# Gather, expert additions, x transposes and gate units one tile later, a down part from the middle of the expert stage to its end

## The chip, the cores and the metric

The kernel runs on one core of a Trainium2 chip, as one program that is launched once. The metric is the device time of that launch in microseconds (us), lower is better, as the median of a few runs. TensorE is PE in the profile, VectorE is DVE, ScalarE is ACT, GpSimd is POOL and SyncE is SP.

## The reference

Three layers follow each other, all in float32, with 4 batches of 576 tokens (2304 tokens of width 512):

```python
def _attn_ref(q, k, v):            # q, k, v: (4, 8, 576, 64)
    scores = scale * np.matmul(q, k.transpose(0, 1, 3, 2))
    kth = np.partition(scores, -32, axis=-1)[..., -32:-31]
    scores = np.where(scores >= kth, scores, -1000000000.0)
    attn = softmax(scores)
    return np.matmul(attn, v)

def _moe_ref(x, w_skip, w_gate, w1, w2):   # 8 experts, 512 -> 1024 -> 512
    do_compute = x @ w_skip > 0
    logits = xc @ w_gate                   # xc: the tokens that compute
    e_idx = np.argmax(logits, axis=1)
    y[mask] = gate_w[mask, None] * (np.maximum(xc[mask] @ w1[e], 0) @ w2[e])
    out[do_compute] = xc + y

def _moe2_ref(x, w_gate, w_val, w_out):    # 512 -> 1536 -> 512
    g = x @ w_gate
    return (g * sigmoid(g) * (x @ w_val)) @ w_out
```

## The kernel before

**Chunks and tiles.** The 2304 tokens are four chunks, one for each batch. A chunk's attention is 36 tiles of 128 query rows (`WIN = 36`: 4 head pairs of 9 tiles), numbered n = 36 c + w. The program is written out by hand as a loop over chunks c and tiles w, the same loop on all engines. Beside attention tile w of chunk c stands a piece of the later layers of chunk c - 1 (m = c - 1 in `beside`). After the four attention chunks comes a fifth round, in which only the later layers of the last chunk are left. Below, "chunk 0" to "chunk 3" are values of m, so the later layers of chunk 0 run beside the attention of batch 1, and those of chunk 3 run alone.

**An attention tile.** PE makes the scores of tile n + 4 (L973, L974), ACT copies them to `sc` (L563), DVE finds the 32nd largest value with four MAX8 (L772) and three MATCH_REPLACE8 (L781), ACT makes the exponential (L570), POOL masks it with two operations (L486, L488; the function `mask`), PE transposes the result (L982), ACT copies it (L574), and PE multiplies with the values (L993, L998). DVE's loop is at tile n + 2 when the others are at n; ACT's copy of scores n + 4 waits until POOL has done mask n, since there are four `sc` buffers. Each engine takes its instructions strictly in the order written.

**The pieces beside it, by tile w.** Router at w = 1 (PE L1013, L1020), ranks at 2, slots and the scatter of tokens at 3 and 4. The experts take tiles 6 to 21, two tiles for each of the 8 experts (PE L1061 and L1073), with 4 MB of weights for each expert streamed by SP into a ring of five 1 MB buffers `e`. At `W_LATE = 22` a loop under an `If` handles experts with more than 64 tokens (`late_experts`; PE, ACT and SP all read a count and branch). POOL then gathers the expert outputs from DRAM (`gather`, L515, five indirect DMAs, three and two), after `experts_stored` has waited for their stores, with a count and an `If` of its own:

```python
                if w == W_LATE:
                    gather(m, range(0, 3))
                if w == W_LATE + 1:
                    gather(m, range(3, NT))
```

DVE adds them to x (`add_experts`, L882) at `W_ADD` and `W_X`, PE transposes x (`turn_x`, L1110) at `W_X` and `W_X + 1`, ACT and DVE split it in two parts (L661, L887), and from `W_GATE` on PE runs the 24 gate units (`unit`, L1124 to L1126; 24 matmuls each), with ACT (L668) and DVE (L892, L899) behind each. `units_at` spreads the 24 units over tiles `W_GATE` to 35.

**Down parts.** The last product of chunk m - 1 (in code, m of the chunk before the one whose experts run) is done in 10 parts of 18 matmuls each (`down`, L1140 to L1142, half of it ahead of the tile's transposes and half behind), at the tiles in `DOWN_AT`. Each needs `ah` from ACT (`ahi`, L676) and `al` from POOL (`alo`, L520), which stand at the tiles of `HI_AT`, `alo` one tile later. Every second part ends a row block, which ACT copies (`keep_out`, L682) and SP stores. The first gate unit of a chunk waits until the last of these copies is done (`o_copied`), since bank pD is used by both. Chunk 0 has no down parts beside it. The last chunk's own ten parts come at the very end.

Of the kernel before, what the change touches and what calls it, by code (L numbers as in the profile page):

```python
# [19 lines left out]
NE, FE = 8, 1024  # L20
# [30 lines left out]

W_ROUTE, W_RANKS, W_PLACE, W_TURN, W_EXP = 1, 2, 3, 5, 6
W_LATE = W_EXP + 2 * NE
W_ADD, W_X, W_GATE = W_LATE + 1, W_LATE + 2, W_LATE + 5
DOWN_AT = (2, 3, 4, 5, W_EXP + NE, W_LATE, W_LATE + 1, W_LATE + 2, W_LATE + 3, W_LATE + 4)
HI_AT = (0, 1) + DOWN_AT[:-2]
PAIRS = NE // 2
WO_AT = range(W_EXP, W_EXP + FC, 2)
# [28 lines left out]
def build(nc, qx, kx, vx, w9, w1, w2, wg, wv, wo, cst, tri, out):  # L87
    ctx = ExitStack()
    with ctx:
# [202 lines left out]
        def down_part(w):  # L292
            return DOWN_AT.index(w) if w in DOWN_AT else None

        def split_part(w):
            return HI_AT.index(w) if w in HI_AT else None
# [160 lines left out]
        def _(pool):  # L457
# [32 lines left out]
            def split_rest(s):  # L490
                par = s % 2
                pool.wait_ge(split_hi, s + 1)
                if s < FC:
                    nc.gpsimd.tensor_tensor(wl[par][:, :, :, :], wr[par][:, :, :, :], wh[par][:, :, :, :], ALU.subtract).then_inc(split_lo, 1)
                else:
                    f = 2 * (s - FC)
                    nc.gpsimd.tensor_tensor(wol[:, f:f + 2, :], wor[par][:, :, :], woh[:, f:f + 2, :], ALU.subtract).then_inc(split_lo, 1)

            def scatter(m, ts):

                if 0 in ts:
                    if m == 0:
                        pool.wait_ge(scratch_zeroed, 48)
                    pool.wait_ge(slots_ready, m + 1)
                for t in ts:
                    pool.indirect_dma_start(xs, bass.IndirectOffsetOnAxis(ap=slot[:, t:t + 1], axis=0), xn[:, t, :], None,
                                            bounds_check=SLOTS - 1, oob_is_err=False).then_inc(scattered, 16)

            def gather(m, ts):

                if 0 in ts:
                    pool.wait_ge(scattered, 16 * NT * (m + 1))
                    experts_stored(pool, m, pool_seat)
                for t in ts:
                    pool.indirect_dma_start(yg[t][:, :], None, ys, bass.IndirectOffsetOnAxis(ap=slot[:, t:t + 1], axis=0)).then_inc(gathered[t], 16)  # L515

            def alo(m, k):
                n, t, s = KD * m + k, k // 2, k % 2
                pool.wait_ge(a_hi, n + 1)
                nc.gpsimd.tensor_tensor(al[s][:, :, 0:rows(t)], a32[:, s * HFC:(s + 1) * HFC, t * P:t * P + rows(t)], ah[s][:, :, 0:rows(t)],  # L520
                                        ALU.subtract).then_inc(a_lo, 1)

            def beside(c, w):
                m = c - 1
                if m == 0 and w - 1 in WO_AT:
                    split_rest(FC + WO_AT.index(w - 1))
                if w == W_PLACE:
                    scatter(m, range(0, 2))
                if w == W_PLACE + 1:
                    scatter(m, range(2, NT))  # L530
                if w == W_LATE:
                    gather(m, range(0, 3))
                if w == W_LATE + 1:
                    gather(m, range(3, NT))
                if m and split_part(w - 1) is not None:
                    alo(m - 1, split_part(w - 1))

            for c in range(CH + 1):
                for w in range(WIN):
                    if c < CH:  # L540
                        n = c * WIN + w
                        g, step = n // VT * 2 + 2 + (n % VT > MID), (n - 1) % VT % MID
                        mask(n)
                        if g < HEADS and n % VT and step == 2:
                            q_rest(g)
                            k_rest(g)
                        if n == 2:
                            zero_scratch()
                    if c == 0:
                        if w % 3 == 1:  # L550
                            split_rest(w // 3)
                    else:
                        beside(c, w)
# [693 lines left out]
```

## Time and profile before

| | us |
|---|---|
| median of 3 runs | 1366.05 |
| range of these runs | 1364.19 to 1369.32 |
| the profiled execution, device time | 1363.95 |
| its span, first to last instruction | 1362.1 |
| PE busy in it | 1167.5 (86%) |
| DVE busy | 879.9 (65%) |
| POOL busy | 701.4 (51%) |
| ACT busy | 557.3 (41%) |
| mean granted PE clock | 0.92 |

The profiled execution is 2.1 us below the median of the runs, and its device time is 1.85 us above its span. Busy shares are means over the whole kernel. The five rounds begin (first attention copy, or the router for the last one) near 21, 217, 491, 797 and 1085 us. In the stretches that the text speaks of, tile 22 begins near 365, 647 and 953 us for chunks 0, 1 and 2, and the last expert of chunk 3 ends near 1204 us.

### The profile page before, as it was taken

How to read it: one execution, taken by the hardware profiler on the slowest of the kernel's cores; microseconds unless marked ns; L12 is line 12 of the kernel's file. 1: busy time of each engine (PE TensorE's matmuls, PEld its weight loads, DVE VectorE, ACT ScalarE, POOL GpSimd, SP SyncE). 2: the span in 40 equal slices, each digit the busy share in tenths (PEclk: the TensorE clock that was granted, in tenths of full speed). 3: DMA queues.
4: the chain of work that ended last, by engine and by line, in shares of the span. 5: the costliest groups of instructions: out<-in, count | busy, mean ns of one | idle time of the engine just before them, and what ended most of it. 6: DMA issues, size and time to landing. Idle time of an engine off the chain costs nothing.

```text
span 1362.1 us, 32397 instructions
## 1 busy us (share of the span) xinstructions
PE 1167.5 (86%) x13132; PEld 1006.6 (74%) x13132; DVE 879.9 (65%) x1845; ACT 557.3 (41%) x1116; POOL 701.4 (51%) x459
## 2 busy tenths in 40 slices
PE   5575667699889998999799988999899987789989
PEld 4464556577679986787589976777699866668986
DVE  8999897977697789777376789766768320012210
ACT  5556564465443354554243355545432211111111
POOL 5988885777563258665453358655732240020012
PEclk9867666699989999999899999999899989989989
DMA  5643426399644452999334452996324359934411
GB/s 160 235 140 121 139 97 245 109 385 389 229 137 143 155 184 83 367 339 323 114 134 145 153 183 79 370 343 236 136 97 152 123 180 386 389 125 157 160 58 35
DMA packets 127199, 263.41 MB, mean 193 GB/s; under 512 B 8823, under 2 KB 25591, under 8 KB 126784
## 3 DMA queue, kind: packets, MB, share of 16 engines
q1 hardware_dynamic: 118240, 245.35, 51.3%
q0 software_dynamic: 3520, 11.52, 2.4%
q10 hardware_dynamic: 5280, 4.33, 1.0%
q8 instruction: 111, 1.82, 0.6%
q14 instruction: 48, 0.39, 0.1%
HBM read 233.27 MB, written 31.07 MB: 194 GB/s over the span
## 4 chain that ended last, share of the span: by engine, by line
PE 65%; POOL 11%; issue 9%; DVE 5%; ACT 4%; DMA 4%; ACTq 1%; POOLq 0%; DVEq 0%; SPq 0%
PE pA L1061 9%; PE pC L1073 8%; PE psTU L982 5%; PE psTU L998 4%; POOL sc L486 3%; PE psS L973 3%; PE pD L1140 3%; PE pD L1141 3%; PE pD L1142 3%; POOL ex L488 3%; DMA e<-in_w 3%; PE pA L1124 2%; PE pB L1124 2%; PE psS L974 2%; PE pA L1126 2%
## 5 line engine op out<-in xcount | busy, mean ns | idle before, releaser
L486 POOL TENSOR_SCALAR sc<-sc,m 128x576 f32<-128x576 f32 x144 | 250.8, 1742 | 224.2 <-DVE m L772 164.0
L772 DVE MAX8 m<-wk 128x8 f32<-128x576 f32 x432 | 310.3, 746 | 0.1
L781 DVE MATCH_REPLACE8 wk<-m,wk 128x576 f32<-128x576 f32 x288 | 213.9, 743 | 0.0
L488 POOL TENSOR_TENSOR ex<-sc,ex 128x576 f32<-128x576 f32 x144 | 205.5, 1427 | 12.0
L982 PE MATMUL psTU<-cs,ex 128*128 128x128 f32 x720 | 132.3, 316 | 73.3 <-POOL ex L488 64.0
L520 POOL TENSOR_TENSOR al<-a,ah 128x768 fp32r<-128x768 f32 (+1 forms) x40 | 67.0, 1676 | 216.4 <-ACT ah L676 216.3
L982 PEld LDWEIGHTS psTU<-cs,ex 128*128 128x128 f32 x720 | 101.0, 162 | 95.3 <-POOL ex L488 76.1
L772 DVE MAX8 m<-sc 128x8 f32<-128x576 f32 x144 | 108.7, 755 | 85.4 <-ACT sc L563 84.8
L563 ACT ACTIVATE sc<-psS 128x576 f32<-128x576 f32 x144 | 93.7, 651 | 155.5 <-POOL ex L488 98.5
L574 ACT ACTIVATE pT<-psTU 128x640 f32<-128x640 f32 x144 | 101.7, 706 | 131.1 <-PE psTU L982 130.3
L998 PE MATMUL psTU<-vb,pT 128*64 128x65 f32 x2560 | 114.1, 242 | 36.0 <-ACT pT L574 32.4
L1061 PE MATMUL pA<-xTe,e 128*64 128x64 f32 x4224 | 132.1, 223 | 13.3 <-issue 8.1
L998 PEld LDWEIGHTS psTU<-vb,pT 128*64 128x64 f32 x2560 | 98.6, 153 | 60.6 <-ACT pT L574 37.4
L1061 PEld LDWEIGHTS pA<-xTe,e 128*64 128x64 f32 x4224 | 127.3, 138 | 19.6 <-issue 11.4
L973 PE MATMUL psS<-kh,qs 128*128 128x288 f32 x320 | 119.2, 385 | 23.3 <-issue 11.7
L1073 PE MATMUL pC<-e,hT 128*64 128x256 f32 x1056 | 125.0, 388 | 9.7 <-ACT hT L636 5.7
L882 DVE SCALAR_TENSOR_TENSOR xn<-yg,gate,xn 128x512 f32<-128x512 f32 x20 | 19.2, 966 | 157.3 <-DMA yg<-ys_scratch,slot 157.3
L570 ACT ACTIVATE ex<-sc,ngm 128x576 f32<-128x576 f32 x144 | 111.9, 777 | 13.5 <-ACT ngm L567 0.4
L1073 PEld LDWEIGHTS pC<-e,hT 128*64 128x64 f32 x1056 | 76.4, 139 | 48.3 <-issue 9.7
L1140 PE MATMUL pD<-woh,ah 128*128 128x512 f32 (+1 forms) x216 | 93.7, 434 | 20.3 <-POOL al L520 19.5
L781 DVE MATCH_REPLACE8 wk<-m,sc 128x576 f32<-128x576 f32 x144 | 106.9, 743 | 0.0
L974 PE MATMUL psS<-kl,qs 128*128 128x288 f32 x320 | 102.2, 331 | 2.3 <-issue 2.3
(148 smaller groups left out, 2435.5 us busy)
## 6 DMA issues: line engine op xcount, KB each, us to landing
e<-in_w SPq DMA_DIRECT2D x132, 1024.0 KB, 9.2
wh<-wh_scratch SPq DMA_DIRECT2D x48, 512.0 KB, 3.6
wl<-wl_scratch SPq DMA_DIRECT2D x48, 512.0 KB, 4.6
rq<-in_qx SPq DMA_DIRECT2D x32, 320.0 KB, 4.6
rk<-in_kx SPq DMA_DIRECT2D x32, 288.0 KB, 4.2
wh_scratch<-wh SPq DMA_DIRECT2D x12, 512.0 KB, 2.7
wl_scratch<-wl SPq DMA_DIRECT2D x12, 512.0 KB, 4.1
vb<-in_vx SPq DMA_DIRECT2D x16, 325.0 KB, 3.8
```

Source lines behind the costliest of these rows:

```text
L486: nc.gpsimd.tensor_scalar(sc[n % SB][:, :], sc[n % SB][:, :], m8[n % SB][:, TOPK - 1:TOPK], None, ALU.is_ge).then_inc(mask_ready, 1)
L488: nc.gpsimd.tensor_tensor(ex[n % 2][:, 0:S], sc[n % SB][:, :], ex[n % 2][:, 0:S], ALU.mult).then_inc(probs_ready, 1)
L570: nc.scalar.activation(ex[n % 2][:, 0:S], sc[n % SB][:, :], ACT.Exp, bias=ngm[n % 2][:, :], scale=SCALE).then_inc(exp_ready, 1)
L772: nc.vector.max(m8[n % SB][:, 8 * r:8 * r + 8], (wk[n % 2] if r else sc[n % SB])[:, :]).then_inc(done, 1)
L781: nc.vector.match_replace(out=wk[n % 2][:, :], in_to_replace=m8[n % SB][:, 8 * r:8 * r + 8], in_values=(wk[n % 2] if r else sc[n % SB])[:, ...
L973: nc.tensor.matmul(psS[:, a, 0:S // 2], qs[i][:, col:col + P], kh[i][:, keys], start=i == heads[0], stop=False)
L974: last = nc.tensor.matmul(psS[:, a, 0:S // 2], qs[i][:, col:col + P], kl[i][:, keys], start=False, stop=i == heads[-1])
L982: last = nc.tensor.transpose(psTf[:, c * P:(c + 1) * P], ex[n % 2][:, c * P:(c + 1) * P], ident)
L998: last = nc.tensor.matmul(o[64 * g:64 * g + 64, 0:D + 1], pT[:, c, 64 * g:64 * g + 64], vb[hh][:, c, int(p > MID), :], start=c == 0, stop= ...
L1061: last = nc.tensor.matmul(pA[64 * g:64 * g + 64, f * XS:(f + 1) * XS], weights[:, c, i * P + 64 * g:i * P + 64 * g + 64], xTe[:, c, col:co ...
L1073: last = nc.tensor.matmul(pC[64 * g:64 * g + 64, 0:DM // 2], hT[:, f, :], weights[:, i, g * (DM // 2):(g + 1) * (DM // 2)], start=f == 0, ...
L1140: nc.tensor.matmul(o, hi, woh[:, fc, :], start=fc == 0, stop=False)
```

## The change

`W_ADD`, `W_X` and `W_GATE` go up by one tile (23, 24, 27 become 24, 25, 28), and so do the two gathers on POOL. `DOWN_AT` changes from (2, 3, 4, 5, 14, 22, 23, 24, 25, 26) to (2, 3, 4, 5, 22, 23, 24, 25, 26, 27): part 4 leaves tile 14 and stands at tile 22, and parts 5 to 9 each come one tile later. `HI_AT` follows: `ahi` of parts 6 to 9 moves from tiles 14, 22, 23, 24 to 22, 23, 24, 25, and `alo` from one tile behind these. `units_at` now spreads the 24 units over 8 tiles with three each; before it was 9 tiles, six with three and three with two.

```diff
-W_ADD, W_X, W_GATE = W_LATE + 1, W_LATE + 2, W_LATE + 5
-DOWN_AT = (2, 3, 4, 5, W_EXP + NE, W_LATE, W_LATE + 1, W_LATE + 2, W_LATE + 3, W_LATE + 4)
+W_ADD, W_X, W_GATE = W_LATE + 2, W_LATE + 3, W_LATE + 6
+DOWN_AT = (2, 3, 4, 5, W_LATE, W_LATE + 1, W_LATE + 2, W_LATE + 3, W_LATE + 4, W_LATE + 5)
 HI_AT = (0, 1) + DOWN_AT[:-2]
...
-                if w == W_LATE:
+                if w == W_LATE + 1:
                     gather(m, range(0, 3))
-                if w == W_LATE + 1:
+                if w == W_LATE + 2:
                     gather(m, range(3, NT))
```

POOL's order at tiles 22 to 24 of chunk 1, where L486 and L488 are a tile's mask, L279 to L289 the count and the `If`, L515 the gathers and L520 `al`. Before:

```order
L488 TENSOR_TENSOR ex<-sc,ex 128x576
L279 TENSOR_LOAD tab
L279 ISA x2
L287 COMPARE_AND_BRANCH
L288 ISA
L289 ISA
L287 UNCONDITIONAL_BRANCH
L515 DMA yg<-ys_scratch,slot 128x512 x3
L486 TENSOR_SCALAR sc<-sc,m 128x576
L488 TENSOR_TENSOR ex<-sc,ex 128x576
L515 DMA yg<-ys_scratch,slot 128x512 x2
L520 TENSOR_TENSOR al<-a,ah 128x768
```

And now:

```order
L488 TENSOR_TENSOR ex<-sc,ex 128x576
L486 TENSOR_SCALAR sc<-sc,m 128x576
L488 TENSOR_TENSOR ex<-sc,ex 128x576
L279 TENSOR_LOAD tab
L279 ISA x2
L287 COMPARE_AND_BRANCH
L288 ISA
L289 ISA
L287 UNCONDITIONAL_BRANCH
L515 DMA yg<-ys_scratch,slot 128x512 x3
L520 TENSOR_TENSOR al<-a,ah 128x768
L486 TENSOR_SCALAR sc<-sc,m 128x576
```

The mask of tile 23 now stands ahead of the wait and the three gathers, and one more `al` (that of part 6, which stood at tile 15) stands behind them, ahead of the mask of tile 24.

DVE's order where chunk 0's last units meet the first tile of the next round (th is the gate, a the product; the two L772 are the last two MAX8 of two tiles, and L818 begins the normalisation). Before:

```order
L892 SCALAR_TENSOR_TENSOR th<-th,pA 128x288
L781 MATCH_REPLACE wk<-m,sc 128x576
L781 MATCH_REPLACE wk<-m,wk 128x576
L899 SCALAR_TENSOR_TENSOR a<-th,pB 128x288
L892 SCALAR_TENSOR_TENSOR th<-th,pC 128x288
L772 MAX m<-wk 128x8 x2
L899 SCALAR_TENSOR_TENSOR a<-th,pD 128x288
L781 MATCH_REPLACE wk<-m,wk 128x576
L818 TENSOR_SCALAR rden<-xu 128x5x2
```

And now:

```order
L892 SCALAR_TENSOR_TENSOR th<-th,pC 128x288
L781 MATCH_REPLACE wk<-m,sc 128x576
L781 MATCH_REPLACE wk<-m,wk 128x576
L899 SCALAR_TENSOR_TENSOR a<-th,pD 128x288
L892 SCALAR_TENSOR_TENSOR th<-th,pA 128x288
L772 MAX m<-wk 128x8 x2
L899 SCALAR_TENSOR_TENSOR a<-th,pB 128x288
L892 SCALAR_TENSOR_TENSOR th<-th,pC 128x288
L781 MATCH_REPLACE wk<-m,wk 128x576
L899 SCALAR_TENSOR_TENSOR a<-th,pD 128x288
L818 TENSOR_SCALAR rden<-xu 128x5x2
```

The last unit's gate (the last L892) stood ahead of the pair of MAX8 and now stands behind it, since tile 35 has three units where it had two.

## Rows read from the trace of the kernel before

**Rows 1.** The page, busy time of each engine: us, share of span, instructions.
```profile
PE 1167.5 (86%) x13132; PEld 1006.6 (74%) x13132; DVE 879.9 (65%) x1845; ACT 557.3 (41%) x1116; POOL 701.4 (51%) x459
```

**Rows 2.** Windows, chunk 1: stretch, length; PE, PEld, DVE, ACT, POOL busy; PEclk; DMA share, GB/s.
```profile
584.40:593.20 8.80, 8.80 (x75) 6.72 (x74) 6.48 (x14) 3.33 (x8) 3.54 (x3) 1.00 0.99 345
593.20:601.10 7.90, 7.90 (x168) 6.96 (x169) 3.35 (x7) 3.42 (x7) 0.44 (x1) 1.00 0.87 299
601.10:607.00 5.90, 5.73 (x65) 4.15 (x67) 4.92 (x10) 3.87 (x10) 5.82 (x4) 1.00 1.03 352
```

**Rows 3.** The same view, last expert to first unit, chunks 0 to 3.
```profile
364.80:397.20 32.40, 21.60 (x195) 18.55 (x196) 26.05 (x50) 16.22 (x34) 24.22 (x17) 0.79 0.47 154
647.20:703.90 56.70, 46.51 (x440) 36.30 (x439) 28.48 (x54) 21.27 (x43) 32.01 (x22) 0.94 0.37 126
952.60:994.60 42.00, 37.78 (x276) 30.14 (x275) 28.70 (x54) 19.84 (x39) 32.18 (x22) 0.92 0.33 114
1203.60:1234.80 31.20, 25.90 (x110) 18.38 (x111) 8.51 (x10) 6.18 (x12) 8.65 (x8) 0.89 0.40 132
```

**Rows 4.** Timeline of POOL: start, length, instruction, [idle before <- releaser], chunks 0 to 2.
```profile
365.84 1.06 POOL L515 DMA_INDIRECT yg<-ys_scratch,slot  x1 [2.58 <-issue]
...
641.57 1.41 POOL L488 TENSOR_TENSOR ex<-sc,ex 128x576 f32<-128x576 f32 x1
664.93 1.05 POOL L515 DMA_INDIRECT yg<-ys_scratch,slot  x1 [21.95 <-issue]
...
675.04 1.86 POOL L520 TENSOR_TENSOR al<-a,ah 128x768 fp32r<-128x768 f32 x1
...
956.31 2.28 POOL L486 TENSOR_SCALAR sc<-sc,m 128x576 f32<-128x576 f32 x1
```

**Rows 5.** Timeline of PE behind the late experts, chunks 1 and 2.
```profile
664.21 0.37 PE L973 MATMUL psS<-kh,qs 128*128 128x288 f32 x1 [4.07 <-issue]
...
672.37 1.33 PE L982 MATMUL psTU<-cs,ex 128*128 128x128 f32 x5 [4.01 <-POOL ex L488]
...
960.14 0.58 PE L973 MATMUL psS<-kh,qs 128*128 128x288 f32 x1 [4.22 <-issue]
```

**Rows 6.** Busy time and granted clock around that wait, chunk 1.
```profile
665.40:675.50 10.10, 6.09 (x18) 4.49 (x17) 5.86 (x11) 2.22 (x4) 8.90 (x8) 0.67 0.33 99
```

**Rows 7.** Chunk 0: DVE's first addition, and the stretch ahead of the units.
```profile
370.36 0.75 DVE L882 SCALAR_TENSOR_TENSOR xn<-yg,gate,xn 128x512 f32<-128x512 f32 x1 [7.74 <-DMA yg<-ys_scratch,slot]
...
390.40:397.20 6.80, 5.97 (x59) 5.67 (x60) 6.80 (x15) 2.42 (x5) 3.16 (x2) 1.00 0.48 142
```

**Rows 8.** Busy time, a tile with three units and one with two.
```profile
409.10:420.70 11.60, 11.60 (x103) 11.37 (x103) 7.11 (x16) 3.50 (x9) 3.15 (x2) 1.00 0.52 182
...
468.50:476.80 8.30, 8.30 (x79) 8.07 (x78) 5.12 (x13) 4.23 (x9) 3.92 (x3) 1.00 0.38 126
```

**Rows 9.** The two turns to the next round on PE, and the clock behind the first.
```profile
494.90 1.33 PE L982 MATMUL psTU<-cs,ex 128*128 128x128 f32 x5 [1.58 <-POOL ex L488]
...
801.18 0.76 PE L982 MATMUL psTU<-cs,ex 128*128 128x128 f32 x5 [1.57 <-POOL ex L488]
...
494.90:507.30 12.40, 11.75 (x144) 10.20 (x145) 11.29 (x27) 6.60 (x12) 8.65 (x6) 0.87 1.03 384
```

**Rows 10.** The last chunk: its experts, its part 4, then PE and POOL.
```profile
1120.00:1195.00 75.00, 58.92 (x1024) 46.62 (x1024) 0.00 (x0) 9.01 (x17) 1.81 (x1) 0.95 1.04 383
1156.90:1161.20 4.30, 4.30 (x22) 3.28 (x20) 0.00 (x0) 0.63 (x2) 0.00 (x0) 1.00 1.05 387
...
1216.86 0.80 PE L1140 MATMUL pD<-woh,ah 128*128 128x512 f32 x1 [3.90 <-POOL al L520]
...
1208.89 1.00 POOL L515 DMA_INDIRECT yg<-ys_scratch,slot  x1 [40.46 <-issue]
...
1188.00:1194.00 6.00, 5.16 (x26) 3.24 (x26) 0.00 (x0) 0.60 (x1) 0.00 (x0) 0.50 1.02 373
1217.00:1223.50 6.50, 6.50 (x20) 5.09 (x21) 2.64 (x3) 0.00 (x0) 0.76 (x1) 0.63 0.02 9
```

## The prediction, made before the changed kernel was run

> **What bounds it now.** I read the page's busy times first, then the windows by stretch, then the timelines of the engines where TensorE idles. TensorE is busy for 86% of the span [rows 1], but that is a mean over stages. In the expert tiles it is full: tiles 13 and 14 of chunk 1, which hold half of down part 4 each, take 8.8 and 7.9 us, all of it busy, and an ordinary expert tile takes 5.9 with 5.73 busy [rows 2]. The gate tiles are full too: 11.6 of 11.6 with three units, 8.3 of 8.3 with two [rows 8]. So a unit costs 3.3 and the attention in such a tile 11.6 - 3 x 3.3 = 1.7. Work moved from one full stretch to another gains nothing. Time can only come from idle stretches of TensorE, or from its clock, which falls to its lower level behind them.
>
> The idle lies between the last expert and the first unit [rows 3]: 10.8 us in chunk 0, 10.2 in chunk 1, 4.2 in chunk 2, 5.3 in chunk 3, the last at a granted clock of 0.89. In chunk 1 two waits of this stretch matter here [rows 5]: 4.07 us at the exit of the late experts' loop, with no releaser ("issue"), and 4.01 us in front of the transposes of tile 23, released by POOL's mask. POOL had ended mask 22 at 643.0 and then stood 21.95 us in front of the first gather, until the late expert was stored [rows 4]; mask 23 was queued behind that gather. Chunk 2 has no late expert: its one long wait, 4.22, is again "issue" [rows 5].
>
> **What the change does, part by part.** The listing shows that it does what it says, so that it doesn't is no rival.
>
> *Part 4 from tile 14 to tile 22, the others one tile on.* In chunks 1 and 2 (m; chunk 0 has no down parts) both ends are full stretches. Tiles 13 and 14 lose 8.8 + 7.9 - 2 x 5.9 = 4.9, tile 27 gets the same, and the 24 units cost the same over 8 tiles as over 9. Sum 0, if the expert stage can run faster: its DMA share is 0.99, 0.87 and 1.03 in these tiles [rows 2], so it might become the weights that set the pace. Bounds for the two chunks 0 and +4 (half of 2 x 4.9 given back to the weights); I take 0, because the ordinary tile already keeps 5.9 us at share 1.03.
>
> *Gathers behind mask 23, chunk 1.* Mask 23 now runs in the 21.95 us in which POOL stands still [rows 4], so TensorE finds it ready and the 4.01 goes. With it goes a fall of the clock: the 10.1 us around it have a mean of 0.67, which is 0.33 x 10.1 = 3.3 us lost [rows 6], half ahead of the wait (behind the 4.07, which stays) and half behind it. So -4.0 - 1.7 = -5.7. What is late next: `al` of part 6 comes behind three gathers, at 664.93 + 3 x 1.3 + 1.9 = 670.7, and TensorE, from 664.2 on, needs it after one tile of about 8 us, at 672; mask 24 is ready about 4 us later, when half a down part, 2.2 us, and the scores have passed. It is tight: bounds -5.7 to 0.
>
> *Chunk 2.* No wait on POOL is removed, the 4.22 stays, and TensorE's order beside it is equally full: 0, bounds -1 to +2.
>
> *Chunk 0.* DVE waits 7.74 us for its first gathered tile and is then full up to the units (6.80 of 6.80 in the last stretch) [rows 7]. It now does one attention tile (4.9 us of DVE, rows 2) before that wait, while the gather is issued one mask, some 3.3 us, later: 1.6 gained. But one more tile of pure attention stands ahead of the units; at DVE's pace it takes 4.9, and TensorE has only 1.7 of work for it: 3.2 lost. Against this stand small waits of TensorE that shrink. I take +1.0; bounds -2.2 (the 3.2 is all hidden and the check's 2.58 wait [rows 4] counts in part) and +3.2.
>
> *The turn to the next round, two of them (chunks 0 and 1).* TensorE waits 1.58 and 1.57 for mask 1 of the next round [rows 9], since the last MAX8 of that tile stands behind the gate of unit 23, unit by unit. With three units in tile 35 the MAX8 stands behind unit 22's gate only, and TensorE has one more unit of 3.3 us in between: both waits go, -3.2. Behind the first one the clock is 0.87 over 12.4 us, 0.13 x 12.4 = 1.6 lost; I take 1.2 of it, as other small gaps lie there too. Sum -4.4, bounds -5.5 and 0. The turn to chunk 3's round has no attention behind it: 0.
>
> *The last chunk.* Here the experts run alone and the weights set the pace: DMA share 1.04 over 75 us, TensorE 58.92 busy, so part 4, 4.3 us, is free at tile 14 [rows 10]. At tile 22 it is not: +4.3. Then TensorE waits 3.90 for `al`, which stands behind five gathers; part 6, the next to need one, stands behind three. Two launches of 1.3 less: -2.5. The fall behind this wait, 0.63 over 6.5 us, costs 2.4 and should go. Sum -0.6; the two other gathers delay the next `al` a little, so I take 0. Bounds: -3 (the experts also end earlier) and +7.0 (+4.3, no wait shortened, and one more fall like that at 1188, 0.5 for 6.0 us, 2.7).
>
> **The sum.** 0 - 5.7 + 0 + 1.0 - 4.4 + 0 = -9.1. Against the profiled execution, 1363.95, that is 1354.9. The median stands 2.1 higher, so 1366.05 - 9.1 = 1357.0.
>
> A measurement of this kernel can tell about 0.5%, 6.8 us, from no change.
>
> **A rule on branches.** At the skipped or ended loop TensorE idles 4.07 and 4.22 with nothing released [rows 5], and POOL's `If` stands ahead of its gathers. The Trainium skill (Runtime: NRT & Kernel Launch, Instruction fetch mechanics) says that a taken branch to a target outside the instruction window waits for a fetch. By that, moving the gathers can't remove the 4 us on TensorE, which I keep, and POOL pays its branch between mask 23 and mask 24 instead of under its wait for the stores; this is what rival 4 prices.
>
> **Rivals.**
> 1. *The wait re-forms.* In chunk 1 TensorE waits for `al` 6 or mask 24 as long as it did for mask 23. For: both now stand behind the three gathers; the margins above are 1 to 2 us. Against: POOL has the mask of tile 23 behind it. Then -9.1 + 5.7 = -3.4: 1362.6.
> 2. *The last chunk pays.* The part comes out of its cover and nothing shrinks, +7.0: 1366.05 - 9.1 + 7.0 = 1364.0. For: share 1.04. Against: the 3.90 wait is plainly POOL's queue.
> 3. *More clock comes back.* Chunk 0's stretch has 0.79 over 32.4 us, 6.8 us lost [rows 3]; if its idle shrinks, half may return, and the last experts may end 2.5 earlier: 1357.0 - 3.4 - 2.5 = 1351.1. The Trainium skill (TensorE: Matmul & The Clock Gate, Part 1) says that activity releases the throttle and idleness brings it back. By that rule the gain is larger than the waits alone; the falls in rows 6 and 9 do follow waits.
> 4. *POOL becomes the bound of the gather tile, slower.* In tile 23 POOL has a mask of up to 2.28 + 1.5 = 3.8, the check, 2.6 when unhidden, three launches, 3.9, and `al`, 1.9: 12.2 us, and TensorE a tile of 7.9. Excess 4.3, in each of three chunks (chunk 0 has no `al` but only a small tile): +12.9, and chunk 1's gain is gone: 1366.05 + 12.9 - 4.4 + 1.0 = 1375.6. It decides if POOL's lead over TensorE at tile 23 is below 4.3. Against: TensorE's 4 us of "issue" stand right ahead of tile 23, so POOL has that lead.
>
> **Chances.** Forecast 0.46, rival 1 0.18, rival 2 0.14, rival 3 0.14, rival 4 0.08. Faster by over 0.5% (below 1359.2): nine tenths of the forecast and all of rival 3, rounded up, 0.57. Slower by over 0.5%: rival 4, 0.08. Within: 0.35. The range runs from rival 3 with a margin of 1, 1350.0, to rival 2 with a margin of 1, 1365.0; it leaves out rival 4 and the tails.
>
> **What would show it.** Right: in chunk 1 no wait of PE on POOL near tile 23, the long POOL idle still there but behind two masks, and the clock back sooner; the 4.07 and 4.22 still there; no 1.58 and 1.57 at the turns; chunk 3's first unit as far behind its last expert as now, 31.2 us; tiles 13 and 14 of chunks 1 and 2 at 5.9. Wrong: a PE wait on `al` or `ex` of some us at tile 24, expert tiles longer than 5.9 with PE waiting for `e`, units starting 3 us or more later in chunk 3, or clock falls where there were none.

## The result, and the profile after

The changed kernel takes 1357.85 us (median of 8 runs, 1354.25 to 1362.95), the kernel before 1370.09 in the same comparison (8 runs, 1364.19 to 1373.04). The two medians stand 12.2 us apart, a ratio of 0.9911. The comparison's own estimate, which is not the quotient of the medians and is the one used below, is 0.9932, with a 95% interval of 0.9904 to 0.9959. Two later comparisons of the same pair, each with more runs of the kernel before, gave 0.9906 (0.9874 to 0.9937) and 0.9923 (0.9895 to 0.9951). The forecast was 9.1 us of 1366.05, a ratio of 0.9933. Single runs of one kernel spread by 9 to 17 us within a comparison, as much as the effect or more, so what follows compares ratios over many runs, and stretches of profiles.

The page of the changed kernel, the line that answers to [rows 1], and its busy time by stretch: tiles 13 and 14 of chunk 1, then last expert to first unit for chunks 0 to 3, then the first turn (columns as in [rows 2]).

```profile
PE 1171.8 (86%) x13132; PEld 1009.9 (75%) x13132; DVE 883.8 (65%) x1845; ACT 558.0 (41%) x1116; POOL 700.8 (52%) x459
```

```profile
587.50:594.30 6.80, 6.80 (x67) 4.96 (x68) 4.91 (x10) 3.20 (x8) 3.13 (x2) 1.00 1.01 343
594.30:600.10 5.80, 5.80 (x159) 5.56 (x161) 4.91 (x10) 2.93 (x8) 3.15 (x2) 1.00 0.99 365
...
364.60:398.20 33.60, 25.12 (x224) 22.25 (x225) 30.11 (x58) 18.80 (x39) 25.81 (x18) 0.75 0.46 148
645.00:703.70 58.70, 52.11 (x487) 41.37 (x486) 34.49 (x62) 24.58 (x49) 33.81 (x23) 0.94 0.37 125
942.60:990.10 47.50, 44.11 (x323) 35.29 (x322) 33.08 (x62) 23.06 (x45) 32.98 (x23) 0.93 0.28 93
...
1197.00:1228.00 31.00, 28.27 (x130) 20.31 (x129) 7.80 (x10) 7.03 (x13) 10.96 (x9) 0.99 0.41 133
...
494.00:509.30 15.30, 13.94 (x139) 11.85 (x138) 13.41 (x31) 5.92 (x12) 9.42 (x6) 0.67 0.94 348
```

Tiles 13 and 14 went from 8.8 + 7.9 to 6.8 + 5.8, and stayed full. In the four stretches TensorE's idle fell against [rows 3]: from 10.8, 10.2, 4.2 and 5.3 us to 8.5, 6.6, 3.4 and 2.7 (length less busy time), though the first holds one attention tile more, the last one down part, and the two others both. The last line is what went against the forecast: behind the first turn the clock is 0.67 for 15.3 us, where it was 0.87 for 12.4 [rows 9].

TensorE's and GpSimd's timelines in chunks 1 and 2, where [rows 4] and [rows 5] have the waits (start, length, instruction, idle before it and what ended it):

```profile
663.00 0.58 PE L973 MATMUL psS<-kh,qs 128*128 128x288 f32 x1 [5.02 <-issue]
...
949.29 0.58 PE L973 MATMUL psS<-kh,qs 128*128 128x288 f32 x1 [3.39 <-issue]
```

```profile
662.96 1.04 POOL L515 DMA_INDIRECT yg<-ys_scratch,slot  x1 [18.92 <-issue]
```

These two are TensorE's only idle stretches over 0.3 us behind the late experts in chunks 1 and 2 up to the units in this profile. The 4.01 us in front of the transposes of tile 23 are gone. GpSimd still stands before the gather, 18.92 us where it was 21.95; the difference is about the mask of tile 23, done first. The "issue" idle stays, as the prediction kept it, but with other lengths: 5.02 and 3.39 us, where it was 4.07 and 4.22.

At the two turns the waits of 1.58 and 1.57 us [rows 9] are gone as well; TensorE's next idle there is for the router's copy on ScalarE:

```profile
496.17 0.64 PE L1020 MATMUL pC<-w9s,xTr 128*64 128x9 f32 x16 [1.36 <-ACT xTr L614]
...
801.32 0.64 PE L1020 MATMUL pC<-w9s,xTr 128*64 128x9 f32 x16 [1.36 <-ACT xTr L614]
...
1207.86 0.47 PE L1140 MATMUL pD<-woh,ah 128*128 128x512 f32 x1 [1.95 <-POOL al L520]
...
1228.01 0.37 PE L1124 MATMUL pA<-xh,wh 128*128 128x288 f32 x1 [0.73 <-issue]
```

The last two lines are of the last chunk: the wait for `al` is 1.95 us where it was 3.90 [rows 10].

**Where the time went.** The change was profiled three times in all. This table sets the three against the one profile of before. Each stretch runs between two starts read from the timelines: ScalarE's copy L574 of the named attention tile, the first router copy L614 of the last round, and the end of the program.

| stretch | before | change, three profiles | mean difference | forecast |
|---|---|---|---|---|
| start to tile 22 beside chunk 0 | 364.8 | 364.6, 365.7, 365.6 | +0.5 | 0 |
| chunk 0: tile 22 to the next round | 126.1 | 126.4, 127.3, 127.3 | +0.9 | +1.0 |
| two turns: tiles 0 and 1 | 16.4 + 17.4 | 18.3 + 14.1, 18.3 + 14.1, 14.1 + 15.6 | -2.3 | -4.4 |
| chunk 1: tile 2 to the next round | 289.9 | 286.9, 285.9, 286.1 | -3.6 | -5.7 |
| chunk 2: tile 2 to the last router | 270.7 | 268.6, 269.2, 267.8 | -2.2 | 0 |
| the last round | 276.8 | 276.4, 276.3, 272.9 | -1.6 | 0 |

The differences sum to -8.3, as the spans do: 1355.2, 1356.8 and 1349.4, mean 1353.8, against 1362.1. That is less than the 9 to 13 us of the comparisons, and the one profile of before explains it: its 1363.95 us lies below the median of that kernel in every comparison (1368 to 1370). So a single row of this table can be off by some us.

### The profile page after: what moved, and what is told of

The parts are those of the page before. It is cut to its first block, busy times and chain, and to the rows that moved or that the text cites. A ratio compares the mean times of both kernels' runs of the same rounds, so it can differ in the third digit from the quotient of the medians.

```text
span 1355.2 us, 32397 instructions
## 1 busy us (share of the span) xinstructions
PE 1171.8 (86%) x13132; PEld 1009.9 (75%) x13132; DVE 883.8 (65%) x1845; ACT 558.0 (41%) x1116; POOL 700.8 (52%) x459
## 4 chain that ended last, share of the span: by engine, by line
PE 65%; POOL 10%; issue 9%; DVE 5%; DMA 5%; ACT 4%; ACTq 1%; SPq 0%; POOLq 0%; DVEq 0%
PE pA L1061 8%; PE pC L1073 8%; PE psTU L982 5%; PE psTU L998 4%; DMA e<-in_w 3%; PE psS L973 3%; PE pD L1140 3%; PE pD L1142 3%; PE pD L1141 3%; POOL sc L486 3%; POOL ex L488 2%; PE pC L1124 2%; PE psS L974 2%; PE pD L1124 2%; PE pC L1126 2%
## 5 line engine op out<-in xcount | busy, mean ns | idle before, releaser
L486 POOL TENSOR_SCALAR sc<-sc,m 128x576 f32<-128x576 f32 x144 | 250.2, 1737 | 225.2 <-DVE m L772 159.4
L772 DVE MAX8 m<-wk 128x8 f32<-128x576 f32 x432 | 310.0, 745 | 0.1
L488 POOL TENSOR_TENSOR ex<-sc,ex 128x576 f32<-128x576 f32 x144 | 205.1, 1425 | 12.0
L772 DVE MAX8 m<-sc 128x8 f32<-128x576 f32 x144 | 108.7, 755 | 83.5 <-ACT sc L563 82.9
L574 ACT ACTIVATE pT<-psTU 128x640 f32<-128x640 f32 x144 | 101.6, 706 | 125.5 <-PE psTU L982 124.8
L520 POOL TENSOR_TENSOR al<-a,ah 128x768 fp32r<-128x768 f32 (+1 forms) x40 | 67.3, 1683 | 161.5 <-ACT ah L676 161.3
L973 PE MATMUL psS<-kh,qs 128*128 128x288 f32 x320 | 120.2, 388 | 23.7 <-issue 12.2
L1140 PE MATMUL pD<-woh,ah 128*128 128x512 f32 (+1 forms) x216 | 94.0, 435 | 17.4 <-POOL al L520 17.4
```

Source lines behind the costliest of these rows:

```text
L486: nc.gpsimd.tensor_scalar(sc[n % SB][:, :], sc[n % SB][:, :], m8[n % SB][:, TOPK - 1:TOPK], None, ALU.is_ge).then_inc(mask_ready, 1)
L488: nc.gpsimd.tensor_tensor(ex[n % 2][:, 0:S], sc[n % SB][:, :], ex[n % 2][:, 0:S], ALU.mult).then_inc(probs_ready, 1)
L772: nc.vector.max(m8[n % SB][:, 8 * r:8 * r + 8], (wk[n % 2] if r else sc[n % SB])[:, :]).then_inc(done, 1)
L973: nc.tensor.matmul(psS[:, a, 0:S // 2], qs[i][:, col:col + P], kh[i][:, keys], start=i == heads[0], stop=False)
L1140: nc.tensor.matmul(o, hi, woh[:, fc, :], start=fc == 0, stop=False)
```

## The experiments

My theory was that of the prediction: the time comes from masks that no longer stand behind a wait (chunk 1's gather, the last MAX8 at the turns), with some clock behind each, while moving part 4 is worth nothing, free in the attention rounds and paid for in the last. Its rivals are named with each run. Each ratio is to the kernel before on the same chip, and a few of its parts in a profile are given beside it. The first four runs below shared one chip, the next four another and the last three a third. The changed kernel was among the first and the last of these groups; the ratios of the middle one are set against its 0.9906 to 0.9932 from the other chips. "Tile 22 to first tanh" is the stretch from tile 22 to ScalarE's tanh of the first gate unit.

### The changed kernel again, beside the others

> The changed kernel once more, beside the others on one chip. Theory (the sum of the prediction): 9.1 us under the kernel before. In its first profile the turn from chunk 0 to the next round showed both waits gone but a granted clock of 0.67 for 15.3 us behind it, against 0.87 for 12.4 us before. Theory A, that this fall comes with the order of the change: the same fall near 495 to 509 us in this profile. Rival B, that where the clock falls behind a turn is chance of the execution: another value here, and a total that differs by some us with it.

It gave 0.9906 (0.9874 to 0.9937), median 1357.21. In this profile the clock behind the first turn was again low:

```profile
494.90:510.00 15.10, 13.74 (x140) 11.97 (x140) 12.95 (x30) 7.05 (x14) 9.93 (x6) 0.66 1.02 376
```

That speaks for theory A; a third profile decides it below. TensorE's waits in chunk 1 show that the new place of the gather is tight: a wait for a mask is back, small and two tiles later (tile 25), in this profile (and with 1.11 us in the third).

```profile
663.89 0.58 PE L973 MATMUL psS<-kh,qs 128*128 128x288 f32 x1 [5.50 <-issue]
...
681.62 0.77 PE L982 MATMUL psTU<-cs,ex 128*128 128x128 f32 x5 [1.22 <-POOL ex L488]
```

### The gathers alone back

```diff
-                if w == W_LATE + 1:
+                if w == W_LATE:
                     gather(m, range(0, 3))
-                if w == W_LATE + 2:
+                if w == W_LATE + 1:
                     gather(m, range(3, NT))
```

> The changed kernel with the two gathers alone back at tiles 22 and 23 on GpSimd (additions, x transposes, units and down parts stay where the change put them). Theory: the wait of about 4 us of TensorE for the mask of tile 23 in chunk 1 comes back with a fall of the clock, so the kernel is 4 to 6 us slower than the changed one, and the turns stay as in the changed one. Rival (the gain of chunk 1's stretch comes from the additions and x transposes standing later, not from the mask ahead of the gather): no such wait, within 1.5 us of the changed kernel.

It gave 0.9992 (0.9968 to 1.0017): the whole gain of the change is gone, 8.6 thousandths or about 12 us from its neighbour's 0.9906, more than the 4 to 6 expected. TensorE's timeline has the waits back, in chunk 1 and in the last chunk:

```profile
667.09 1.33 PE L982 MATMUL psTU<-cs,ex 128*128 128x128 f32 x5 [2.79 <-POOL ex L488]
...
1214.47 0.48 PE L1140 MATMUL pD<-woh,ah 128*128 128x512 f32 x1 [4.41 <-POOL al L520]
```

The second line is what I had not priced: with the gathers back, `al` of part 6 stands behind all five, so the last chunk waits 4.41 us for it and not 1.95, and its stretch from last expert to first tanh is 36.0 us against 32.8 to 34.2. From tile 22 to the first tanh chunk 1's stretch is 65.4 us, against 60.3, 60.9 and 60.5 for the change. The two turns kept 14.1 and 16.8 us, without their waits. Since the turns' gain is still in this kernel, the loss is larger than what the gathers' place brought by itself (4.7 us, next run): the edit also makes a combination that is worse than before in the last chunk. Chunk 1's 4.8 us and the last chunk's 2.7 account for 7 or 8 of the 12; the rest isn't located. The rival, that the later additions and transposes carry the gain, is out.

### The gathers alone moved, in the kernel before

```diff
-                if w == W_LATE:
-                    gather(m, range(0, 3))
                 if w == W_LATE + 1:
-                    gather(m, range(3, NT))
+                    gather(m, range(0, NT))
```

> The kernel before with one edit: all five gathers stand at tile 23, behind its mask; the rest is untouched (part 4 at tile 14, units over 9 tiles). Theory: the 4.0 us wait in chunk 1 goes, with half of the clock fall, 5.7 us; chunk 0's additions wait up to 3.3 us longer, so 2 to 5 us faster than before in all. The turns keep their waits of 1.6 us. Rival (a late gather alone only moves the wait to the additions and the x transposes): within 1.5 us of the kernel before, with TensorE waiting at tile 24 or 25 instead.

It gave 0.9966 (0.9944 to 0.9988), 4.7 us, within the 2 to 5 of the theory. The wait at tile 23 is gone; a smaller one stands at tile 24, so the rival has a part of the truth:

```profile
668.69 0.37 PE L971 MATMUL psS<-kh,qs 128*128 128x288 f32 x1 [4.07 <-issue]
...
682.05 0.77 PE L980 MATMUL psTU<-cs,ex 128*128 128x128 f32 x5 [1.68 <-POOL ex L488]
```

Chunk 1's stretch, tile 22 to first tanh, fell from 58.3 to 55.0 us.

### Three units in the last gate tiles, in the kernel before

```diff
-    first = UNITS - 2 * n
-    return range(2 * g + min(g, first), 2 * (g + 1) + min(g + 1, first)) if 0 <= g < n else range(0)
+    twos = 3 * n - UNITS
+    return range(3 * g - min(g, twos), 3 * (g + 1) - min(g + 1, twos)) if 0 <= g < n else range(0)
```

> The kernel before with one edit: the 24 units are spread over the same nine tiles as 2,2,2,3,3,3,3,3,3 in place of 3,3,3,3,3,3,2,2,2, so that tile 35 has three units; gathers, additions and down parts stay. Theory: the waits of 1.58 and 1.57 us of TensorE at the two turns go, 3.2 us faster, and up to 1.2 more if the clock fall behind the first turn goes. Rival A (what goes at the turn comes back as a deeper clock fall, as in the first profile of the change): the two waits are gone and the total is within 1.5 us of the kernel before. Rival B (the waits at the turns have another cause): they are still there.

It gave 0.9946 (0.9916 to 0.9977), 7.4 us, more than the 3.2 to 4.4 expected, though the interval holds 4.4. The waits at the turns are gone and chunk 1's wait is still there, with 3.10 us:

```profile
672.62 0.94 PE L982 MATMUL psTU<-cs,ex 128*128 128x128 f32 x5 [3.10 <-POOL ex L488]
```

So the turn's gain belongs to the number of units in tile 35 and to nothing else in the change. Rivals A and B are out. Why the mean gain exceeds the two waits is not shown by one profile.

### The two winning edits together

The diff is that of the two experiments above.

> The kernel before with the two edits that won singly: all five gathers behind the mask of tile 23, and units 2,2,2,3,3,3,3,3,3. Part 4 stays at tile 14, and the units over nine tiles. Theory (the change lives on the mask ahead of the gather and on the third unit of tile 35, and moving part 4 and the rest one tile later is worth nothing by itself): the sum of the two, 0.9966 and 0.9946, so 0.9912, within 3 us of the changed kernel (0.9906 to 0.9932). Rival (the shift of additions, x transposes and part 4 carries some of the gain too): 4 us or more behind the changed kernel.

It gave 0.9915 (0.9886 to 0.9943), the sum of the single gains, and the same as the change within the uncertainty. So the shift of additions, transposes and part 4 adds nothing that can be measured. In its profile chunk 1's stretch was 54.6 us, the turns 14.1 each.

### Part 4 back at tile 14

```diff
-DOWN_AT = (2, 3, 4, 5, W_LATE, W_LATE + 1, W_LATE + 2, W_LATE + 3, W_LATE + 4, W_LATE + 5)
+DOWN_AT = (2, 3, 4, 5, W_EXP + NE, W_LATE, W_LATE + 1, W_LATE + 2, W_LATE + 3, W_LATE + 4)
```

> The changed kernel with part 4 alone back at tile 14 (and its successors at 22 to 26), so that tile 27 has neither a down part nor units. Theory: in the attention chunks tile 27 runs at VectorE's pace, 4.9 us for 2.1 us of work on TensorE, +2.8 us in chunks 1 and 2 each; the last chunk's part 4 is free again under the weights, -3 to -4.3 us. In all +1 to +3 us against the changed kernel. Rival (the part is hidden wherever it stands and tile 27 is no loss): 4 us faster than the changed kernel.

It gave 0.9910 (0.9880 to 0.9939). Against the change (0.9906 to 0.9932) that is no difference that can be told, so the totals decide neither way. The stretches do better: the last chunk gained as both sides expected, 29.7 us from last expert to first tanh against 32.8 to 34.2. For tile 27 the theory's +2.8 in each of two chunks is not seen: chunk 1 took 284.5 us (285.9 to 286.9 with the change) and chunk 2 269.9 (267.8 to 269.2). In both chunks tiles 13 and 14 took 4.2 us more than with the change (16.7 to 16.8 for 12.5 to 12.7), and tiles 26 and 27 together 3.2 less (11.6 for 14.8), so the part's place costs 1.0 a chunk and not 2.8. What chunk 1 gains by it has a place. The "issue" idle behind its late expert is shorter:

```profile
659.97 0.58 PE L973 MATMUL psS<-kh,qs 128*128 128x288 f32 x1 [3.92 <-issue]
```

Over all profiles this idle goes with the place of part 4. With the part at tile 14 (the kernel before and the five others of that kind, chunk 1): 3.76 to 4.11 us. With the part at tile 22 (seven profiles): 5.02 to 5.50. In chunk 2 it is the other way, 3.92 to 4.23 against 3.39 to 3.63. What differs ahead of the branch is one part: tile 22 holds a part in either case, but with the old table six parts of the chunk stand ahead of the branch and with the new one five, 18 matmuls and 18 weight loads fewer (6495 matmuls in the trace of before up to chunk 1's branch, 6477 in that of the change).

### Part 4 back in the last round alone

`down_part` and `split_part` take the round as well, and use the old table when it is the last:

```diff
+LAST_DOWN_AT = (2, 3, 4, 5, W_EXP + NE, W_LATE, W_LATE + 1, W_LATE + 2, W_LATE + 3, W_LATE + 4)
...
-        def down_part(w):
-            return DOWN_AT.index(w) if w in DOWN_AT else None
+        def down_part(w, c=0):
+            at = LAST_DOWN_AT if c == CH else DOWN_AT
+            return at.index(w) if w in at else None
```

> The changed kernel, but in the last round alone, where no attention runs, the down parts stand as before (part 4 at tile 14, 5 to 9 at 22 to 26). Theory: part 4 is free under the weights and TensorE waits 1.4 us for al of part 7 behind three gathers, so the last chunk's stretch from last expert to first unit falls from 33 to 34 us by 3 to 4 us, and the expert stage stays as long: 3 to 4 us faster than the changed kernel. Rival (the stage then ends later by the part, since TensorE needs the time as well): no change.

It gave 0.9878 (0.9839 to 0.9917), median 1350.88. From last expert to first tanh the last chunk took 29.4 us, and its wait for `al` of part 7, now behind three gathers, is this:

```profile
1205.39 0.50 PE L1144 MATMUL pD<-woh,ah 128*128 128x512 f32 x1 [1.07 <-POOL al L524]
```

The expert stage before it, router copy to last expert, took 116.0 us (118.0 in its repetition below) against 118.3, 116.6 and 115.7 with the change: no longer with the part inside than without. So under the weights the part is free, and behind them it costs its 4 us.

### More work on GpSimd behind the gathers

```diff
                     gather(m, range(0, 3))
+                    if m < CH - 1:
+                        for k in range(6):
+                            t = idle
+                            wait(pool, idle_done, 6 * m + k)
+                            nc.gpsimd.tensor_tensor(t[:, :].rearrange("p (a b) -> p a b", a=2), cs[:, 0:P].unsqueeze(1).to_broadcast([P, 2, P]),
+                                                    cs[:, 0:P].unsqueeze(1).to_broadcast([P, 2, P]), ALU.subtract).then_inc(idle_done, 1)
```

> The changed kernel with six small operations more on GpSimd right behind the first three gathers, in the three attention rounds, about 4.2 us in all; their result is used by nothing. It measures GpSimd's lead there, which rival 4 of the prediction doubts. From the changed kernel's trace the mask of tile 24 is ready 3.3, 2.3 and 9.1 us before TensorE takes it in chunks 0, 1 and 2, but that of tile 25 only 1.2, 0.1 and 3.0 us. Theory: chunk 0 and 1 lose 3 to 4 us each and chunk 2 about 1, so 6 to 9 us slower than the changed kernel. Rival (the lead is a whole tile): within 2 us.

It gave 0.9999 (0.9969 to 1.0028), 7 to 9 thousandths or 9 to 13 us above the change's ratios, over the theory's 6 to 9. The added operations, with the shortest, median and longest in ns, and what TensorE then waits for in chunk 1:

```profile
L539 POOL TENSOR_TENSOR idle<-cs x18: 612/614/1123, 371.0 to 961.3; 128x256 f32<-128x256 f32 x18
```

```profile
675.67 0.47 PE L1148 MATMUL pD<-woh,ah 128*128 128x512 f32 x1 [1.49 <-POOL al L522]
...
678.78 0.76 PE L990 MATMUL psTU<-cs,ex 128*128 128x128 f32 x5 [0.82 <-POOL ex L490]
...
686.95 0.77 PE L990 MATMUL psTU<-cs,ex 128*128 128x128 f32 x5 [1.54 <-POOL ex L490]
```

Chunk 0's stretch (tile 22 to first tanh) grew from 35.2 to 36.3 us to 40.6, chunk 1's from 60.3 to 60.9 to 64.8, and chunk 2's stayed at 48.0. The six operations hold GpSimd for 4.8 to 5.2 us, more than the 6 x 0.61 us of their median. In the first profile of the change the mask of tile 24 is ready 2.7, 2.3 and 9.1 us before TensorE takes it in chunks 0, 1 and 2, and that of tile 25 0.7, 0.1 and 3.0 us. So the added time cost most of its length in the two chunks with the small leads, and nothing in the third. The margin of rival 4 is real, and small in two of three chunks.

### The change a third time, the last round again, and a combination

The third run changes the two winning edits in the last round, where the gathers are split again:

```diff
                 if w == W_LATE + 1:
-                    gather(m, range(0, NT))
+                    gather(m, range(0, 3 if c == CH else NT))
+                if w == W_LATE + 2 and c == CH:
+                    gather(m, range(3, NT))
```

> The changed kernel a third time, as the neighbour of the next run on one chip. Expected: 0.990 to 0.993 of the kernel before. In its two earlier profiles the clock fell for 10.2 us behind the first turn; in the profiles of four other kernels whose tile 35 also has three units it fell there for 0 to 6.8 us. If that fall is chance of the execution, this profile need not have it; if it belongs to the changed kernel, it is there a third time, from about 498 us.

> The changed kernel with the last round's down parts as before (part 4 at tile 14), once more beside the changed kernel. Theory: 4 us faster than its neighbour, 0.987 to 0.990 of the kernel before, and again 29 to 30 us from last expert to first unit in the last chunk against 33 to 34. Rival (the 0.9878 of the first time was a lucky set of runs and the part's place is worth nothing): within 1.5 us of its neighbour.

> The kernel before with the gathers behind mask 23 and three units in the last three gate tiles, as in the earlier combination, but in the last round the gathers are split again, three at tile 23 and two at tile 24, so that al of part 7 stands behind three. Theory: TensorE's wait of 3.74 us for that al in the last chunk falls to 1 to 1.5, and the stretch from last expert to first unit from 32.3 to about 30 us, so 2 us faster than that combination, 0.988 to 0.991 of the kernel before. Rival (the wait is for the gathered rows and not for POOL's queue): the stretch stays at 32.

The change gave 0.9923 (0.9895 to 0.9951), and its clock behind the first turn did not fall this time, with the same instructions in the same order:

```profile
494.90:507.50 12.60, 11.12 (x151) 9.60 (x150) 12.36 (x27) 7.47 (x15) 9.32 (x6) 1.00 1.04 387
```

So the 4 us between the profiles' first turns (18.3, 18.3, 14.1) are chance of the execution; theory A is out. The run with the gathers alone moved says the same from the other side. Its turn is written like that of before and has the same wait of 1.58 us, but the clock behind it was 0.68 over 16.2 us where before had 0.90 over 16.4:

```profile
494.80:511.00 16.20, 14.84 (x145) 12.75 (x146) 13.81 (x31) 6.72 (x13) 9.80 (x6) 0.68 0.83 307
...
494.90:511.30 16.40, 15.75 (x188) 13.43 (x189) 15.29 (x34) 10.40 (x20) 10.92 (x7) 0.90 0.80 300
```

The last round as before gave 0.9900 (0.9849 to 0.9951), 2.3 thousandths or 3 us under its neighbour where 4 were expected, and again 29.3 us from last expert to first tanh against 32.9. The first time it had no changed kernel beside it. The intervals overlap, so the total alone does not prove it; the stretch does, in all four profiles that have the part at tile 14 and three gathers ahead of `al` (29.7, 29.4, 29.3, 28.0 against 32.8, 34.2, 32.9).

The combination with the split gave 0.9879 (0.9842 to 0.9916), median 1351.33. The wait in the last chunk, first without and then with the split:

```profile
1207.98 0.50 PE L1138 MATMUL pD<-woh,ah 128*128 128x512 f32 x1 [3.74 <-POOL al L520]
```

```profile
1205.72 0.50 PE L1140 MATMUL pD<-woh,ah 128*128 128x512 f32 x1 [1.09 <-POOL al L520]
```

The stretch fell from 32.3 to 28.0 us, more than the 2 expected. The wait is 2.65 of it; the rest is clock, which was 0.94 over the 30.4 us from last expert to first unit in the one profile (1.8 us lost) and 1.00 in the other. The wait was GpSimd's queue, and not the gathered rows. These two, the last round as before (0.9878 and 0.9900) and this combination (0.9879), had the lowest ratios measured, some 3 to 6 us under the change; their intervals overlap that of the changed kernel beside the last three, and which of the two is faster isn't settled.

## Why the prediction was right or wrong

The time, its sign and its range held: 9.1 us forecast, 9 to 13 measured (0.9932 to 0.9906). That the sum came so close is in part luck. By the table, chunk 1 and the turns gave 4.2 us less than forecast, and chunk 2 and the last round 3.8 us that the sum had at 0. Step by step:

*Part 4 out of a full stretch into a full stretch, 0.* The tiles lost 4.1 us (16.7 to 12.6) where the prediction said 4.9, and kept the pace at a DMA share of 0.99 to 1.05, so the weights did not take over. With part 4 back the total is the same. The zero held; tile 13 stayed at 6.8 us, where the prediction wanted 5.9.

*The gather behind the mask, chunk 1, -5.7.* The mechanism was right: doing it alone brings 4.7 us, and undoing it alone brings a mask wait back and lengthens the stretch by 4.8. The size was off: the stretch gained 3.6. The 4.01 wait is gone. Two things took back about 2: the "issue" idle ahead of it, which the prediction took as fixed, is 1.0 to 1.4 us longer in all three profiles; and in two of the three a wait of 1.1 to 1.2 us for a mask is back at tile 25, inside the stated bounds. The clock's -1.7 came about as said. Over the 20 us behind the "issue" idle it was 0.83 in before, and 0.86, 0.93 and 0.93 in the three profiles of the change, so 3.4 us lost there became 2.8, 1.4 and 1.4:

```profile
664.20:684.20 20.00, 15.44 (x81) 11.98 (x82) 13.74 (x25) 6.38 (x13) 17.91 (x13) 0.83 0.22 67
...
663.00:683.00 20.00, 20.00 (x120) 16.14 (x121) 14.54 (x24) 9.71 (x19) 18.72 (x13) 0.86 0.25 80
...
663.90:683.90 20.00, 18.78 (x120) 15.19 (x121) 13.53 (x19) 9.66 (x19) 18.55 (x13) 0.93 0.26 80
...
659.90:679.90 20.00, 18.89 (x120) 15.27 (x121) 13.75 (x19) 9.74 (x19) 18.66 (x13) 0.93 0.26 80
```

*Chunk 2, 0.* It gained 2.2. No wait on GpSimd was there to remove. Its "issue" idle at the branch is shorter, 3.39 to 3.56 for 4.22, which is 0.7 of it. Before had another "issue" idle of 1.88 us inside tile 20; of the change's profiles one has such an idle (1.90 us, at tile 18) and two don't. All thirteen profiles together say more. With part 4 at tile 14 this stretch took 268.5 to 271.7 us, mean 270.4 (six), and with the part at tile 22 267.8 to 269.6, mean 268.9 (seven). So 1.5 us go with the place of the part, and the other 0.7 of the 2.2 are within the spread of single profiles. The second idle goes with the place too (0.84 to 1.88 us at tile 20 in all six; 1.90 to 2.18 at tile 18 in five of the seven, none in two), but is as long on average, so it saves nothing. Of the 1.5, 0.6 is the idle at the branch (mean 4.10 against 3.51); the other 0.9 is about the 1.0 that the run with part 4 back shows for the tiles that hold the part.

*Chunk 0, +1.0.* Measured +0.9. The forecast was a choice between bounds of -2.2 and +3.2 and no run isolates its terms, so this agreement is no proof of them.

*The turns, -4.4.* Both waits went, -3.2, and the run with this edit alone shows that the third unit of tile 35 does it. The 1.2 for the clock failed: the fall behind the first turn lasted 10 us in two profiles and was absent in the third. A clock fall was booked as if it were caused by one wait.

*The last chunk, 0.* The round took 0.4, 0.5 and 3.9 us less than before, the third beyond the bound of -3, and its parts were about right: the part costs its 4 us once it is out of the weights' cover (shown by putting it back, 33 to 29 us), and the wait for `al` fell from 3.90 to 1.95, 2.0 less where 2.5 was said, because three gathers and not five stand ahead of it (shown by the split, 3.74 to 1.09). The clock behind that wait came back as said: 0.99 in the first profile from last expert to first unit, where it was 0.89.

*The rivals.* Rival 1 (the wait re-forms) came with a third of its price: 1.1 to 1.2 us in two of three profiles, and 1.68 where all five gathers stand behind the mask. Rival 2 had the right cost of the part but missed what shrank beside it. Rival 3 did not come as a mean; chunk 0's clock stayed low, 0.70 to 0.75 where it had been 0.79. Rival 4 was nearer than its chance of 0.08 suggests: some 5 us more on GpSimd wiped out the gain.

The branch rule cited (Trainium skill, Runtime: NRT & Kernel Launch, Instruction fetch mechanics) agrees with what the runs show: the idle of TensorE at the ended or skipped loop of chunks 1 and 2, 3.39 to 5.50 us in the profiles, stayed wherever the gathers stood, and its length changed when 36 fewer instructions stood ahead of the branch. That its cause is the fetch is not isolated by any run here.

## What to carry to other kernels

Look for an instruction that waits long on an in-order queue, and ask what is queued behind it: one mask standing in front of a wait for stores instead of behind it was worth more than all the matmuls that this change moved. A piece of work that hides under a transfer in one round may stand bare in the last round, so a table of places may want another row for the last round. And where a producer is paced by a unit of work of its consumer (here the last MAX8 behind the last gate), it matters how many units stand in the last tile, even if their sum is the same.

## What was not expected of the hardware

The idle of TensorE at a branch depends on how much code stands ahead of it: 3.8 to 4.1 us in chunk 1 with six down parts ahead and 5.0 to 5.5 with five, and the other way round in chunk 2, 3.9 to 4.2 and 3.4 to 3.6. The branch and the work just around it are the same, a down part in tile 22 included. Why isn't shown.

The granted clock behind the same instructions differs from one execution to the next: 0.66, 0.67 and 1.00 over the 12.6 to 15.3 us behind the first turn in three profiles of one kernel, for 4 us. Such falls may make up a good part of the 9 to 17 us by which single runs of one kernel differ, which no run isolates. In any case a term of some us for the clock can't be read from one profile.
